# The first tile of the busiest expert, routed from half of the attention and run before the full sort

**Trace summary.** One profiled execution on the slowest core, in us unless ns is written; L12 is line 12 of the kernel. 1 busy time (PEld: TensorE's weight loads), 2 busy tenths in 40 slices (PEclk: granted clock), 3 DMA queues, 4 the chain that ended last, 5 costly groups with the idle time before them and its releaser, 6 DMA issues.

```text
span 1104.6 us, 20734 instructions
## 1 busy us (share of the span) xinstructions
PE 1059.6 (96%) x7552; PEld 925.4 (84%) x7552; DVE 553.0 (50%) x1394; ACT 379.6 (34%) x608; POOL 294.4 (27%) x348
## 2 busy tenths in 40 slices
PE   5999993999999999999999989999999999999998
PEld 4788882899999999999999978888888888888886
DVE  6577778621142211112411136676667766776665
ACT  3766641311141211122411213433343333433342
POOL 2787402264446510001101001211112121212110
PEclk8999996899999999999999999999999999999999
DMA  8877515661133111211111011111111111111110
GB/s 282 341 282 279 208 58 226 223 248 55 45 117 115 43 53 47 50 38 38 57 47 58 19 40 38 38 47 38 47 38 47 38 47 38 42 43 38 47 39 29
DMA packets 45834, 100.15 MB, mean 91 GB/s; under 512 B 15584, under 2 KB 18656, under 8 KB 45280
## 3 DMA queue, kind: packets, MB, share of 16 engines
q1 hardware_dynamic: 24832, 51.17, 12.6%
q0 software_dynamic: 9728, 28.39, 8.3%
q10 hardware_dynamic: 11232, 20.01, 4.9%
HBM read 65.80 MB, written 33.76 MB: 90 GB/s over the span
## 4 chain that ended last, share of the span: by engine, by line
PE 91%; DVE 5%; issue 2%; ACT 1%; DMA 1%; SPq 0%; POOL 0%; POOLq 0%; ACTq 0%; DVEq 0%
PE bank L996 7%; PE bank L998 7%; PE bank L997 7%; PE bank L1083 6%; PE bank L1013 6%; PE bank L1012 6%; PE bank L1017 6%; PE bank L1088 6%; PE bank L1084 6%; PE bank L1064 6%; PE bank L1060 6%; PE bank L1059 6%; PE bank L893 4%; PE bank L866 3%; PE bank L1074 3%; PE bank L876 2%
## 5 line engine op out<-in xcount | busy, mean ns | idle before, releaser
L1565 DVE SCALAR_TENSOR_TENSOR reluT_lo<-bank,reluT_hi 128x512 fp32r<-128x512 f32 x76 | 51.9, 691 | 311.8 <-ACT reluT_hi L1254 310.0
L996 PE MATMUL bank<-xT_hi,w_hi 128*128 128x256 f32 x608 | 172.1, 283 | 1.4 <-DVE xT_lo L1558 1.4
L998 PE MATMUL bank<-xT_hi,w_lo 128*128 128x256 f32 x608 | 172.1, 283 | 0.0
L997 PE MATMUL bank<-xT_lo,w_hi 128*128 128x256 f32 x608 | 172.1, 283 | 0.0
L1012 PE MATMUL bank<-w_hi,reluT_hi 128*128 128x512 f32 x304 | 120.2, 395 | 0.0
L996 PEld LDWEIGHTS bank<-xT_hi,w_hi 128*128 128x128 f32 x608 | 116.6, 192 | 2.3 <-issue 1.6
L1013 PE MATMUL bank<-w_lo,reluT_hi 128*128 128x512 f32 x304 | 118.5, 390 | 0.0
L997 PEld LDWEIGHTS bank<-xT_lo,w_hi 128*128 128x128 f32 x608 | 116.6, 192 | 0.7
L998 PEld LDWEIGHTS bank<-xT_hi,w_lo 128*128 128x128 f32 x608 | 116.7, 192 | 0.0
L1083 PE MATMUL bank<-wout_hi,hidT_hi 128*128 128x512 f32 x288 | 115.5, 401 | 1.0 <-ACT hidT_hi L1336 1.0
L1084 PE MATMUL bank<-wout_lo,hidT_hi 128*128 128x512 f32 x288 | 112.6, 391 | 0.0
(11 more groups left out here) (207 smaller groups left out, 1991.0 us busy)
## 6 DMA issues: line engine op xcount, KB each, us to landing
raw<-in_moe_w_dram SPq DMA_DIRECT2D x6, 2048.0 KB, 9.4
y_slot<-y_res ACTq DMA_DIRECT2D x38, 256.0 KB, 2.0
k_raw<-in_k_dram SPq DMA_DIRECT2D x12, 768.0 KB, 9.5
v_raw<-in_v_dram SPq DMA_DIRECT2D x12, 768.0 KB, 11.6
x_tok<-x_pair ACTq DMA_DIRECT2D x4, 2304.0 KB, 7.9
q_raw<-in_q_dram SPq DMA_DIRECT2D x6, 1152.0 KB, 10.2
y_slot<-zero_row SPq DMA_DIRECT2D x1, 3584.0 KB, 18.8
q_raw<-in_q_dram SPq DMA_DIRECT2D x6, 384.0 KB, 10.3
```

Source lines behind the costliest of these rows:

```text
L996: eng.matmul(hT_bank[g][:, f % 2, :], w1_hi[:, c, chunk], xT_hi[:, c, :], start=(c == 0), stop=False)
L997: eng.matmul(hT_bank[g][:, f % 2, :], w1_hi[:, c, chunk], xT_lo[:, c, :], start=False, stop=False)
L998: last = eng.matmul(hT_bank[g][:, f % 2, :], w1_lo[:, c, chunk], xT_hi[:, c, :], start=False, stop=(c == KD - 1))
```

**Old kernel.**

| | before |
|---|---|
| device time, median of 3 | 1104.77 us (1104.47 to 1106.96) |
| the profiled execution | 1106.53 us, span 1104.6 us |
| TensorE matmul busy | 1059.6 us, 96% |
| VectorE busy | 553.0 us, 50% |
| ScalarE busy | 379.6 us, 34% |
| GpSimd busy | 294.4 us, 27% |

**Computes.**

```python
# attention, B=8, H=8, S=576, D=64; keys and values averaged over groups of 8 (Sp=72)
k_p = k.reshape(B, H, Sp, pool, D).mean(axis=3)
v_p = v.reshape(B, H, Sp, pool, D).mean(axis=3)
attn = softmax(scale * np.matmul(q, k_p.transpose(0, 1, 3, 2)))
x = matmul(attn, v_p).transpose(0, 2, 1, 3).reshape(4608, 512)
# mixture of 8 experts, one for each token, F=1024
logits = x @ w_gate + modality_bias[modality_id]
e_idx = np.argmax(logits, axis=1)
for e in range(E):
    mask = e_idx == e
    h = np.maximum(x[mask] @ w1[e], 0.0)
    out[mask] = gate_w[mask, None] * (h @ w2[e])
# dense layer over all tokens
h = out @ w_in
ln = layernorm(h * softmax(h)) * g_ln
y = ln @ w_out
```

**Modification.**

- When the first two pairs (18 steps, 2304 tokens) have their logits, VectorE picks the expert e0 that most of those tokens chose, and ranks its tokens. This is spread over attention steps 22 to 33, between the ordinary work of those steps. TensorE adds 18 one-hot matmuls and three small ones. GpSimd makes 12 of the 18 one-hot matrices, VectorE 6.
- w1 and w2 of e0 are loaded during attention. GpSimd splits them there into high and low parts.
- GpSimd gathers the first 256 tokens of e0. Their transposes are at the last step of attention, and tile 0 runs directly behind attention (`up_tile(0)`, `down_tile(1)`), with the two counting matmuls of the full sort in the middle of its up product and the full sort's one-hot matmuls behind its down product.
- The full sort puts e0 first in the order of experts (`e0_to_front`, 4 operations), so that its tile 0 is the one already done. Tile 1 is the first that waits for the sort.
- The gate's sum and reciprocal and the late ranks move behind the start of tile 1; the constants that GpSimd makes move to the start of the program; the loads and splits of the dense layer's weights start one tile later and use other addresses; `keep_busy` is halved, from 80 matmuls to 40.

The diff, cut to its core (semaphores, addresses and the parts moved unchanged are left out):

```diff
-    IDLE = (80, 20, 24)
+    IDLE = (40, 20, 24)
+    EARLY = 2 * J
+    PICK = 2 * J + LAG - 1
+    LANES_EARLY = 6
...
+            eng.wait_ge(e0_ok, 1)
+            e = eng.value_load(e0_i[0:1, 0:1], min_val=0, max_val=E - 1)
+            eng.wait_ge(keys_ok, 2 * K_PARTS * PAIRS)
+            eng.dma_start(raw_up, w1_v[ds(e, 1)].squeeze(0)).then_inc(w1_in, 16)
+            eng.wait_ge(b0_full, k_turn[PAIRS - 1, NP - 1] + 1)
+            eng.wait_ge(v_kept, 16 * PAIRS)
+            for g, half_raw in enumerate((raw_down[:, 0:KF // 2, :], e_raw_late[:, :, :])):
+                eng.dma_start(half_raw, w2_v[ds(e, 1), :, g * KF // 2:(g + 1) * KF // 2, :].squeeze(0)).then_inc(e_w2_in, 16)
+            eng.sem_inc(w2_in, 16)
...
-            eng.dma_start(raw_up, w1_v[ds(e, 1)].squeeze(0)).then_inc(w1_in, 16)
+            eng.wait_ge(raw_free[1], 1)
+            eng.wait_ge(perm_ok, 1)
             for h in range(2):
-                eng.wait_ge(half_in[h], 16)
-            eng.dma_start(raw_down, w2_v[ds(e, 1)].squeeze(0)).then_inc(w2_in, 16)
+                eng.wait_ge(half_in[h], 32)
+            for a in range(2):
+                eng.wait_ge(x_out[a], 16 * (PAIRS // 2 + 1))
+            wout_v = w_out.rearrange("(t p) f -> p t f", p=P)
             eng.dma_start(win_raw[:, :, :], w_in.rearrange("(t p) f -> p t f", p=P)).then_inc(w_in_in, 16)
...
@@ GpSimd, after its share of the pooling @@
+            eng.wait_ge(w1_in, 16)
+            eng.wait_ge(b0_full, q_turn[(PAIRS - 1) * J - 1] + 1)
+            for f in range(2):
+                half = slice(f * HALF, (f + 1) * HALF)
+                eng.tensor_copy(w1_hi[:, :, half], raw_up[:, :, half]).then_inc(w1_hi_ok[f], 1)
+            eng.wait_ge(e_lane_ok, 1)
+            for c in range(LANES_EARLY, EARLY):
+                eng.tensor_scalar(e_lane_hot[:, c, :], iota_l[:, :], e_lane[:, c:c + 1], None, ALU.is_equal).then_inc(e_hots_ok, 1)
+            for f in range(2):
+                half = slice(f * HALF, (f + 1) * HALF)
+                eng.wait_ge(w1_hi_ok[f], 1)
+                eng.tensor_tensor(w1_lo[:, :, half], raw_up[:, :, half], w1_hi[:, :, half].bitcast(F32), ALU.subtract)\
+                   .then_inc(w1_lo_ok[f], 1)
+            eng.wait_ge(w1_lo_ok[1], 1)
+            eng.sem_inc(raw_free[0], 1)
+            eng.wait_ge(e_perm_ok, 1)
+            eng.wait_ge(v_copied, PAIRS)
+            eng.wait_ge(vT_full, 2 * PAIRS)
+            for a in range(2):
+                eng.wait_ge(x_out[a], 32)
+            for h in range(2):
+                eng.sem_inc(gather_go, 1)
+                eng.indirect_dma_start(out=x_rows[h][:, :], out_offset=None, in_=x_tok[0:EARLY * P, :],
+                                       in_offset=bass.IndirectOffsetOnAxis(ap=perm_e[:, h:h + 1], axis=0)).then_inc(half_in[h], 16)
+                eng.sem_inc(idx_ok[0], 1)
+            eng.wait_ge(e_w2_in, 32)
+            halves = [(g, slice(g * KF // 2, (g + 1) * KF // 2), x) for g, x in enumerate((raw_down[:, 0:KF // 2, :], e_raw_late[:, :, :]))]
+            for g, half, half_raw in halves:
+                eng.tensor_copy(w2_hi[:, half, :], half_raw).then_inc(w2_hi_ok[g], 1)
+            eng.wait_ge(b0_full, q_turn[STEPS - 1] + 1)
+            for g, half, half_raw in halves:
+                eng.wait_ge(w2_hi_ok[g], 1)
+                eng.tensor_tensor(w2_lo[:, half, :], half_raw, w2_hi[:, half, :].bitcast(F32), ALU.subtract).then_inc(w2_lo_ok[g], 1)
+            eng.wait_ge(w2_lo_ok[1], 1)
+            eng.sem_inc(raw_free[1], 1)
...
@@ TensorE @@
+            def early_totals():
+                eng.wait_ge(consts_ok, 3)
+                eng.wait_ge(e_asked, 1)
+                eng.matmul(e_total_bank, all_one[:, :], e_count, start=True, stop=True).then_inc(e_summed, 1)
+            def early_ranks():
+                eng.wait_ge(e_asked, 2)
+                eng.matmul(e_before_bank, before[:, :], e_sel, start=True, stop=True)
+                eng.matmul(e_column_bank, all_one[:, :], e_sel, start=True, stop=True).then_inc(e_summed, 1)
+            def early_places():
+                eng.wait_ge(vw_ok, 2 * PAIRS)
+                eng.wait_ge(e_hots_ok, 2 + EARLY)
+                for c in range(EARLY):
+                    last = eng.matmul(e_sums_bank, e_lane_hot[:, c, :], e_col_hot[:, c, :, :].rearrange("p n t -> p (n t)"),
+                                      start=(c == 0), stop=(c == EARLY - 1))
+                last.then_inc(e_summed, 1)
...
+                if n == STEPS - 1:
+                    tile_transposed(0)
...
+                if n == PICK + 2:
+                    early_totals()
+                if n == PICK + 4:
+                    early_ranks()
+                if n == STEPS - 4:
+                    early_places()
...
+                    if not later(t) and f < 2 * 2 and f % 2 == 0:
+                        eng.wait_ge(pT_read[g], STEPS)
+                    if not later(t) and f == KF // 2:
+                        expert_counts()
+                        eng.wait_ge(norm_done, STEPS - 1)
...
+            up_tile(0)
+            eng.wait_ge(norm_done, STEPS)
+            down_tile(1)
+            slot_tokens()
             keep_busy(IDLE[0])
             eng.wait_ge(perm_ok, 1)
-            tile_transposed(0, IDLE[1:])
-            up_tile(0)
-            tile_transposed(1)
-            expert_tile(1)
+            tile_transposed(1, IDLE[1:])
+            up_tile(1)
+            tile_transposed(2)
...
@@ ScalarE, behind the attention @@
+            relu_hi(0, [0])
+            gate_exps()
+            relu_hi(0, range(1, KF // 2))
+            col_tokens()
+            eng.wait_ge(y_zeroed, 16)
+            y_out(1)
+            tile_hi(1)
             eng.wait_ge(tiles_ok, 2)
-            cut_down_hi(0, 1)
-            relu_hi(0)
-            tile_hi(1)
             up_ready(1)
             half_way = MIN_TILES // 2 + SAFE_TILES // 4
-            expert_tile(1)
+            with eng.If(first_of(1)):
+                cut_down_hi(1, first_of(1))
+            relu_hi(1)
+            tile_hi(2)
+            up_ready(2)
...
@@ VectorE @@
+            def pick_best():
+                eng.wait_ge(consts_ok, 9)
+                eng.wait_ge(bias_ok, 1)
+                eng.wait_ge(q_ok, 2 + PAIRS - 1)
+                eng.wait_ge(lg_ok, EARLY)
+                link(eng.tensor_tensor(e_logits, logits[:, 0:EARLY, :], bias_1[:, 0:EARLY, :], ALU.add))
+                link(eng.tensor_reduce(e_top, e_logits, X, ALU.max))
+                link(eng.tensor_tensor(e_logits, e_logits, e_top.unsqueeze(2).broadcast_to([P, EARLY, E]), ALU.subtract))
+            def pick_onehot():
+                link(eng.scalar_tensor_tensor(out=e_cand, in0=e_logits, scalar=0.0, in1=iota_e[:, :].unsqueeze(1).broadcast_to([P, EARLY, E]),
+                                              op0=ALU.is_equal, op1=ALU.mult))
+                link(eng.tensor_reduce(e_first, e_cand, X, ALU.min))
+                link(eng.tensor_tensor(e_onehot, iota_e[:, :].unsqueeze(1).broadcast_to([P, EARLY, E]),
+                                       e_first.unsqueeze(2).broadcast_to([P, EARLY, E]), ALU.is_equal))
+                link(eng.tensor_reduce(e_is, e_onehot.rearrange("p c e -> p e c"), X, ALU.add))
+                eng.tensor_copy(e_count, e_is).then_inc(e_asked, 1)
+            def pick_expert():
+                eng.wait_ge(e_summed, 1)
+                eng.wait_ge(vw_ok, 2 * PAIRS - 2)
+                link(eng.tensor_reduce(e_most, e_total_bank, X, ALU.max))
+                link(eng.scalar_tensor_tensor(out=e_is, in0=e_total_bank, scalar=e_most[:, 0:1], in1=iota_e[:, :],
+                                              op0=ALU.is_equal, op1=ALU.mult))
+                link(eng.tensor_reduce(e_best, e_is, X, ALU.min))
+                eng.tensor_scalar(e0_i[:, :], e_best[0:1, :], float(E), None, ALU.add).then_inc(e0_ok, 1)
+                link(eng.tensor_scalar(e0_hot[:, :], iota_e[:, :], e_best[:, 0:1], None, ALU.is_equal))
+                link(eng.tensor_scalar(e0_below[:, :], iota_e[:, :], e_best[:, 0:1], None, ALU.is_lt))
+                link(eng.tensor_scalar(e0_not[:, :], e0_hot[:, :], -1.0, 1.0, ALU.mult, ALU.add))
+                link(eng.tensor_tensor(e_cand, e_onehot, e0_hot[:, :].unsqueeze(1).broadcast_to([P, EARLY, E]), ALU.mult))
+                link(eng.tensor_reduce(e_sel_f, e_cand, X, ALU.add))
+                eng.tensor_copy(e_sel, e_sel_f).then_inc(e_asked, 1)
+            def pick_ranks():
+                eng.wait_ge(e_summed, 2)
+                link(eng.tensor_tensor_scan(e_cum, ones_f[:, 0:EARLY], e_column_bank, 0.0, ALU.mult, ALU.add))
+                link(eng.tensor_tensor(e_cum, e_cum, e_column_bank, ALU.subtract))
+                link(eng.tensor_tensor(e_cum, e_cum, e_before_bank, ALU.add))
+                link(eng.tensor_copy(e_rank_i, e_cum))
+                link(eng.tensor_scalar(e_lane_i, e_rank_i, P - 1, None, ALU.bitwise_and))
```

(114 more changed lines are left out.)

373 lines of the change are left out of this document (209 added, 164 removed).

**Predicted.** The prediction took TensorE's 34.7 us wait for the sort behind attention as the bound where the change acts. A gain of 17.5 us less 6 us for longer attention gave 11.5 us less, about 1093.5 us, range 1087 to 1100.

**Outcome.** Run time went up by 0.62%.

The changed kernel is slower: 1111.8 us (median of 8, 1109.25 to 1114.41) against 1104.85 us (median of 8, 1101.89 to 1108.85), a ratio of 1.0062 with a 95% interval from 1.0042 to 1.0082. The profiled execution took 1109.78 us, its span is 1108.0 us.

The account below looks back on a forecast made before the run.

Parts of the forecast that it names:

- That term of 17.5 us: Behind attention: tile 1 starts about 40.5 us after attention's end instead of 58.1, a gain of 17.5 us.
- The step that failed: Inside attention: some added VectorE and TensorE work fits into idle time, and 6 us are lost to longer attention.
- 11 us minus idle time: Over 14 attention steps: about 42 added VectorE operations take some 11 us, part of which fits into idle time.
- 0.7 us of idle time per step: In attention's steps: VectorE has 0.7 us idle, between which the added operations go, over 14 steps.
- the strongest way to the other side: Attention's last steps and tile 0's down product: GpSimd's late splits stall them over 15 us; about 1109 us; slower 0.04.

**Why the prediction was wrong.**

The main cause: the choice of the expert e0 and of its tokens, put on VectorE inside attention, stretched attention by 23.1 us, more than the 18.0 us that the early tile gave; I had allowed 6 us for all that the change adds to attention.

I forecast 1093.5 us, 11.3 us less than before; measured were 1111.8 us, 7 us more (ratio 1.0062, interval 1.0042 to 1.0082).

**What was right.** TensorE stood for 34.7 us between attention and the first expert tile with little to do, and a tile of 23.4 us put there comes off the end. I put tile 1 at 40.5 us behind attention instead of 58.1; it came at 40.0 instead of 58.0. That term of 17.5 us measured 18.0, but the close match is partly luck, since its parts missed by more: tile 0's down product ended 26.1 us behind attention and not 24, the sort's one-hot matmuls took 1.8 us behind it and not 5.7, and from the token list to tile 1 it was 10.5 us and not 9.5. The later tiles keep their period (23.3 us before, 23.4 with the change).

**The step that failed** is the price of a longer attention: "Some of both fits, and I take 6 us as lost." Attention, counted from the second pair's first transposes to its last matmul, became 26.2 us longer (121.2 to 147.4 us). With the choice of the expert and its tokens left out and all else kept it was 3.1 us longer and the whole kernel took 1089.5 us. So loads, splits, gather and transposes were cheap, and the choice, 41 VectorE operations that I had priced at 11 us minus idle time, cost 23.1 us. Their rows add to 20.6 us in the changed kernel's trace. Two causes of about equal size (9.2 and 8.0 us of the 22.3 us by which the medians with and without the choice differ) make up most of it, 5.1 us remain with both mended, the clock is part of both, and a fourth thing comes beside it:

1. *VectorE is held by GpSimd.* I took VectorE's operations at their free durations. While GpSimd subtracts the high part of w1 (the first of e0's two weights), VectorE's one-hot operations stand still until GpSimd's instruction ends: three took 9.20 us instead of 0.57. With GpSimd's subtractions cut to a quarter in length and the same elements in all, the longest took 1.26 instead of about 4.6 us, and the kernel 1103.4 us, 8.4 us less; with the early one-hot matrices moved to GpSimd as well, 1102.6 us, 9.2 us less.
   Not every VectorE operation is held. The changed kernel's timeline during the split of w2:

```profile
192.54 4.52 POOL L810 TENSOR_TENSOR w_lo<-raw,w_hi 128x2048 fp32r<-128x2048 f32 x1
...
193.22 0.69 DVE L1651 TENSOR_TENSOR xT_lo<-bank,xT_hi 128x512 fp32r<-128x512 f32 x1 [1.23 <-ACT xT_hi L1381]
...
196.13 0.20 DVE L1625 RECIPROCAL den<-den 128x8 f32<-128x8 f32 x1
...
197.03 4.61 POOL L810 TENSOR_TENSOR w_lo<-e_raw_late,w_hi 128x2048 fp32r<-128x2048 f32 x1
...
198.46 0.27 DVE L1634 TENSOR_REDUCE logits<-lg_head 128x8 f32<-128x64 f32 x1
...
198.83 3.13 DVE L1790 TENSOR_TENSOR logits<-logits,bias 128x288 f32<-128x288 f32 x1
```

   A subtraction with one input in PSUM, a reciprocal and a sum over one SBUF input run at their usual 0.69, 0.20 and 0.27 us, and the first one with two SBUF inputs takes 3.13 us, until GpSimd is done at 201.64; without GpSimd it took 0.46. The Trainium skill states this lock: on its page "SBUF — State Buffer", section "SBUF: two separate sides", VectorE and GpSimd share a port pair, which is "an **exclusive lock**, not a bandwidth split", taken for the whole instruction by whichever starts first, and on VectorE's side it concerns operations with two SBUF inputs or in a mode that uses two ports. The traces agree, with 9.20 us, 3.13 us and the copy below; in which mode a copy or cast ran no row shows.
   The trace of before had shown it, in an operation that the prediction does not use, a copy within SBUF, with the shortest, median and longest in ns:

```profile
L1445 DVE COPY v_pool<-v_lay x4: 678/1122/3668, 38.6 to 146.1; 72x1024 f32<-72x1024 f32 x4
```

   The copy at 112.87 us took 3.67 us instead of 0.68, and GpSimd's additions were under way there; it ended at 116.54 us, the first of them at 116.00:

```profile
112.87 3.67 DVE L1445 COPY v_pool<-v_lay 72x1024 f32<-72x1024 f32 x1
```

```profile
110.91 8.12 POOL L463 TENSOR_TENSOR v_raw<-v_raw 128x2304 f32<-128x2304 f32 x2 [1.60 <-DMA v_raw<-in_v_dram]
```

   As the strongest way to the other side, with about 1109 us, I had named GpSimd's queue late for its consumers. The measured time is near that, by luck, since the mechanism is another. GpSimd was not late: it had made its one-hot matrices when VectorE began its first group, and later waited 26.9 us for the early list of e0's tokens.

2. *Place in the step.* I read 0.7 us of idle time per step as room. That time lies in front of the normalisation, where VectorE waits for TensorE; the operations were put behind it, where the next step's maximum waits for VectorE and TensorE for the maximum. Doing 30 of them twice, 6.6 us more of VectorE's time, cost 6.4 us: almost none of it fitted. Moving them in front, with the same work, took 8.0 us off (1102.6 to 1094.6 us, both with item 1 mended); TensorE's 6.7 us of waits for the next step's scores less their maximum were gone, 4.2 us of other waits for VectorE came, and tile 0's rows were there in time.

3. *The granted clock.* Behind the 6.96 us stall it was 0.73 over 150 to 175 us, where it had been 1.00, and 16 matmuls that take 1.15 us took 2.19. This is part of what item 1 gave back, not a further sum. In the same way the lower clock at attention's end, where 64 matmuls took 4.16 us with the choice behind and 2.28 us with it in front, is part of item 2.

4. *Halved filling matmuls.* I gave this no term. With 80 instead of 40 of these matmuls without a use the changed kernel took 1106.1 us, 5.7 us less. In the traces 2.7 us of it are a wait of TensorE at the passage to the dense stage that is absent with 80, and 1.7 us are idle time and lower clock before tile 1 (40.0 against 38.3 us behind attention). The kernel before has the wait at the passage too (2.8 us), so against it only the 1.7 us are a loss that the traces show.

With items 1, 2 and 4 mended the kernel takes 1090.0 us, ratio 0.9872 (0.9856 to 0.9888) to the kernel before; with the first two alone 1094.6 us, near the 1093.5 that I had forecast for the change as it stands, though not by my sum: there attention is still 9.9 us longer than before and not 6. What the tile gives was sized rightly; what it costs attention was mis-sized by a factor of four (26.2 us for 6).

What stays open: why TensorE waits at the passage with 40 and 60 filling matmuls and not with 80. It seems to go with the number of TensorE's instructions ahead of it: the kernel without the choice, with 40 and 21 early matmuls fewer, did not have it there either, but 1.0 us in another place. No row names a releaser. Open too is how much of the remaining 7.9 us of longer attention (129.1 against 121.2) belongs to the choice in the kernel with everything mended and GpSimd's copies in pieces too (1089.6 us); the kernel without the choice had 3.1 us.

**What to carry to other kernels.**

Before giving GpSimd long elementwise work beside a busy VectorE, compare in the trace the longest with the shortest duration of VectorE's own copies and two-input operations: a ratio of five, as in the 3.67 and 0.68 us here, is a warning of what added work may meet, and cutting GpSimd's instructions short lowers it. Idle time of an engine in a loop is room only for work placed directly in front of the wait that makes it; the same operations cost 8 us less in front of the normalisation than behind it. When work is moved into a wait, count the filling matmuls again against the idle time that is left, and look at the granted clock behind it.

**What the runs showed of the hardware that was not expected.**

- A GpSimd instruction that reads and writes SBUF holds VectorE's instructions with two SBUF inputs, copies, casts and bf16 or int32 scalar operations within SBUF until it ends: up to 4.6 us for 2048 float32 elements with two inputs, 1.3 us for 512, 1.8 us for a copy of 2048. It was so in the kernel before as well (a copy of 3.67 us instead of 0.68, a sum of 1.50 instead of 0.36).
- A VectorE subtraction with an input in PSUM, a sum over one SBUF input and a reciprocal on 8 elements, each while such a GpSimd subtraction ran, were not held (0.69, 0.27 and 0.20 us).
- TensorE at rest for 2.7 or 3.8 us before tile 1 was followed by the lower clock (in the kernels with 60 and with 40 filling matmuls, 20 matmuls in 2.34 us); at rest for 1.75 us it was not (20 in 1.28 us).
- 40 more matmuls at 210 us took away a wait of 2.4 to 2.7 us at 640 us, in all three changed kernels with 80; in all with 40 or 60 and otherwise the same matmuls it was there. Which property of the program decides it is not shown.
